# Pair 0 of an attention and mixture-of-experts kernel: its loads on two queues, its row copies on three carriers, and pair 1's rows of q moved ahead of its rows of k

## The chip, the cores and the metric

The kernel runs on one core of one Trainium2 chip. The metric is the device time in microseconds (us). The kernel before took 464.65 us, the median of three runs (463.6 to 465.29). TensorE is called PE in the profile, VectorE is DVE, ScalarE is ACT, GpSimd is POOL, and SyncE, which here only issues DMAs, is SP. "SPq" and "ACTq" are the instruction queues of SP and ACT, at DMA issues.

## The reference, cut to what matters

```python
def _attn_ref(q, k, v, proj):                 # q, k, v: 2 batches x 8 heads x 768 x 64; proj: 64 x 6
    q_bits = (np.einsum('bhsd,dk->bhsk', q, proj) > 0)     # 6 hash bits for each row
    k_bits = (np.einsum('bhsd,dk->bhsk', k, proj) > 0)
    mask = q_bucket[:, :, :, None] == k_bucket[:, :, None, :]
    scores = np.where(mask, scale * q @ k.T, -1e9)
    return softmax(scores) @ v
x = attention output as 1536 rows x 512
logits = x @ w_gate; expert = argmax; each of 8 experts: relu(x @ w1) @ w2, up to 384 rows each
```

Only rows of q and k whose six hash bits agree may attend to each other. The change touches the attention part alone.

## The kernel before, in words

Each engine has its own program, written out by hand, and all synchronisation is by named semaphores (`s.high_ready` and so on). The attention runs over 8 pairs of heads. For a pair, 128 partitions hold two heads of 64 dimensions each.

**Preparing a pair.** q and k are loaded (`q_in`, `k_in`). They come in four units of 384 columns, q twice and then k twice. PE transposes a unit (three transposes, L1098), ACT rounds it to the high part of a two-part number (`prep_high`, L542, counted in `high_ready`), and DVE writes what is left as the low part (`prep_low`, L747, counted in `low_ready`). Both go to `split`, which has four rows of 768 columns: q low, k high, q high, k low. From there the rows of each head are copied to two operand tiles, `lo_hi` and `hi_mask`, six copies of 64 partitions x 2 x 768 in all (three for each head). The lower partitions of `hi_mask` hold the mask rows: PE multiplies the projection with q and k (`hash_bits`, L1108, for pair 0; `whole_bits`, L1119, later on), DVE turns the result into bits (L753; for pairs 1 to 7 also into `mask_rows`, L765), and 24 rows of bits for q and k follow, scaled by 1 or by a large number.

**Pair 0** has nothing to hide behind. Its four units go to four PSUM banks, and the six copies are shared: ACT does two (L614, `hi_mask` of both heads), GpSimd two (L430, `lo_hi` rows 0 to 63), DVE one (L965) and one goes by DMA (L310, semaphore `first_part`). Then DVE and ACT write the mask rows straight into `hi_mask` (L772 and L621). The first scores need head 0's rows (`first_h0`), the second ones need head 1's (`first_h1`, `first_part`).

**Pairs 1 to 7** are prepared while the pair before is worked on: units at steps t = 0, 1, 2 and 4 of its twelve steps, the bits at t = 6 and 7. All six copies go by DMA on SP's queue (`move_parts`, L279), then the masks (`move_masks`, L283 and L285). For pair 1 SP waits first for all four low parts (`low_ready` 8).

**Working on a pair** is twelve steps. Each has scores on PE (L1156), the row maximum on DVE (L780), the exponential on ACT (L550), transposes of the result on PE (L1169) and their copies by ACT and DVE; products with v on PE (L1184) follow. SP's queue is one line of DMA issues in program order: a wait in it holds back all behind it.

These lines show how SP went from pair 0 to pair 1:

```python
            load_q(0, 0)
            load_qk(1, 1)
            ...
            sp.wait_ge(s.low_ready, UNITS)
            dst, src = part_moves(0, 1)[1]
            sp.dma_start(dst, src).then_inc(s.first_part, 16)
            load_v(0, 0)
            load_qk(2, 0)
```

Of the kernel before, what the change touches and what calls it, by code (L numbers as in the profile page):

```python
# [24 lines left out]
P = 128  # L25


def build_program(nc, q, k, v, proj, w_gate, w1, w2, out, capacity):
    fp32 = mybir.dt.float32
    fp32r = mybir.dt.float32r  # L30
    bf16 = mybir.dt.bfloat16
    u32 = mybir.dt.uint32
    ALU = mybir.AluOpType
    ACT = mybir.ActivationFunctionType
    AX = mybir.AxisListType

    B, H, S, D = q.shape
    BITS = proj.shape[1]
# [16 lines left out]
    MASKS0, MASKS1 = 4 * 16, 2 * 16  # L55
    FIRST0, FIRST1 = 7, 6
    NT = N // P
# [28 lines left out]
    with ctx:  # L86
# [99 lines left out]
        def bank(name):  # L186
# [16 lines left out]
            prep_T high_ready low_ready bits_ps bits_sbuf whole_ready masks_done first_h0 first_h1 first_part parts_h0 parts_h1 masks_h0  # L203
            masks_h1 scores_ready max_done bias_ready
            exp_done pT0 pT1 pT0_copied pT1_copied pv_done xT_ready tail_ps gates_ps gates_summed logits_read tail_read sums_ready
# [24 lines left out]
        def part_moves(par, h):  # L230

            own = slice(D * h, D * h + D)
            return [(dst.bitcast(fp32), src.bitcast(fp32)) for dst, src in
                    ((lo_hi[par][0:D, :, h], split[own, 0:2]), (lo_hi[par][D:P, :, h], split[own, 2:4]),
                     (hi_mask[par][0:D, :, h], split[own, 1:3]))]

        def k_mask_moves(par):
# [13 lines left out]
        def _(sp):  # L251
# [17 lines left out]

            load_q(0, 0)  # L270
            load_qk(1, 1)
# [34 lines left out]


            sp.wait_ge(s.low_ready, UNITS)
            dst, src = part_moves(0, 1)[1]
            sp.dma_start(dst, src).then_inc(s.first_part, 16)  # L310
            load_v(0, 0)
# [5 lines left out]
            for b in range(B):  # L317
                for h in range(2):
                    sp.dma_start(wg_in[D * h:D * h + D, b, :, h, :], wg[D * h:D * h + D, :, :]).then_inc(s.const_d, 16)
            sp.wait_ge(s.low_ready, UNITS * 2)  # L320
            move_parts(1, 0)
            move_parts(1, 1)
            sp.wait_ge(s.rows_zeroed, 2)
# [64 lines left out]
        def _(gp):  # L388
# [14 lines left out]
            def zero_rows(par):  # L403
# [7 lines left out]

            gp.iota(e_minus[:], [[1, E]], base=-E, channel_multiplier=0,
                    allow_small_or_imprecise_dtypes=True)
# [12 lines left out]

            gp.wait_ge(s.high_ready, UNITS)
# [13 lines left out]

            for i in range(1, PAIRS):
                whole_rows(i)
# [84 lines left out]
        def _(act):  # L528
            def prep_high(i, u, bank_ps):

                x, cols = u // 2, slice(u % 2 * HALF, (u % 2 + 1) * HALF)
                if u == 0 and bank_ps is prep_ps:
                    if isinstance(i, int) and i == 1:
                        act.wait_ge(s.first_h0, FIRST0)
                        act.wait_ge(s.first_h1, FIRST1)
                        act.wait_ge(s.first_part, 16)
                    else:
                        act.wait_ge(s.parts_h0, i * PARTS - PARTS)
# [65 lines left out]
            for h in range(2):  # L604
                act.dma_start(k_in[:, 0, :, h, :],
                              k_pairs[:, h:h + 1, :].rearrange("p a (j d) -> p (a j) d", j=J)).then_inc(s.k_even, 16)
            for h in range(2):
                act.dma_start(proj_in[D * h:D * h + D, :].rearrange("p (n b) -> p n b", n=2),
                              proj[:, None, :].broadcast_to([D, 2, BITS])).then_inc(s.proj_loaded, 16)
            for u in range(UNITS):  # L610
                prep_high(0, u, first_ps[u])
            act.wait_ge(s.high_ready, UNITS)
            for h in range(2):
                act.activation(hi_mask[0][0:D, :, h], split[D * h:D * h + D, 1:3].bitcast(fp32), ACT.Copy)\  # L614
                    .then_inc((s.first_h0, s.first_h1)[h], 1)
            act.wait_ge(s.rows_zeroed, 1)
# [94 lines left out]
        def _(ve):  # L711
# [7 lines left out]
            ve.wait_ge(s.const_v, 1)  # L719
            ve.wait_ge(s.proj_loaded, 32)  # L720
            for h in range(2):
                last = ve.tensor_copy(proj_w[D * h:D * h + D, 2 * BITS * h:2 * BITS * h + 2 * BITS],
                                      proj_in[D * h:D * h + D, :])
            last.then_inc(s.const_v, 1)

            def bit_offsets():
# [14 lines left out]
                ve.wait_ge(s.vchain, 7)  # L741

            def prep_low(i, u, bank_ps):
# [345 lines left out]
        def _(pe):  # L1089
# [46 lines left out]
            def scores(i, t, par, warm):  # L1136
# [3 lines left out]
                if first and t == 0:  # L1140
                    pe.wait_ge(s.first_h0, FIRST0)
                elif t == 0:
                    pe.wait_ge(s.parts_h0, i * PARTS)
                    pe.wait_ge(s.masks_h0, i * MASKS0)
                elif t == 1:
                    if first:
                        pe.wait_ge(s.first_h1, FIRST1)
                        pe.wait_ge(s.first_part, 16)
# [317 lines left out]
```

## Time and profile before

| what | before |
| --- | --- |
| median of three runs (us) | 464.65 |
| profiled execution, its own time (us) | 463.75 |
| span of the profile (us) | 461.8 |
| PE busy (us, share of the span) | 444.8, 96% |
| DVE, ACT, POOL busy (us) | 331.4, 267.3, 79.0 |
| granted TensorE clock, mean | 1.00 |

The span is the time from the first to the last recorded instruction of the profiled execution; its own time is 1.95 us longer. The rows below name an instruction by line, engine, operation, output <- input and shape; "x4" are four instructions in one row, from the start of the first to the end of the last.

### The profile page before, as it was taken

Reading aid. Unit: us, or ns where it says so; the run is one execution under the profiler, and the core shown is the slowest. Engines: PE = TensorE matmul, PEld = TensorE weight load, DVE = VectorE, ACT = ScalarE, POOL = GpSimd, SP = SyncE. Lnnn points to the kernel's source line nnn. Section 1 sums busy time; section 2 is a strip of 40 time slices with the busy share of each in tenths; the row PEclk is TensorE's granted clock in tenths of the full one; section 3 lists DMA queues with packets and bytes.
Section 4 is the critical chain, followed back from the end, with each engine's and each line's share of the span. In section 5 each row is a group of like instructions: output and inputs, shape, how many; then the busy total and the mean of one; then the engine's idle time right before and its main releaser. Section 6 shows DMA issues by size and latency. Waiting matters only on the chain.

```text
span 461.8 us, 8581 instructions
## 1 busy us (share of the span) xinstructions
PE 444.8 (96%) x2876; PEld 346.2 (75%) x2877; DVE 331.4 (72%) x691; ACT 267.3 (58%) x556; POOL 79.0 (17%) x93
## 2 busy tenths in 40 slices
PE   5898999999999999999999998999999999999995
PEld 2566776776676777767767676989999999989894
DVE  4986878778778777788786772985858585858551
ACT  4875766567567566666687523773737373737340
POOL 8400202103002020030046441001010101010101
PEclk9999999999999999999999999999999999999999
DMA  7666487666966789729762437467575748474300
GB/s 137 139 142 154 97 181 215 143 152 200 194 151 177 163 242 306 191 81 204 216 249 70 184 141 262 169 212 270 170 273 161 280 154 293 143 299 132 130 1 32
DMA packets 58548, 82.10 MB, mean 178 GB/s; under 512 B 29350, under 2 KB 32406, under 8 KB 58520
## 3 DMA queue, kind: packets, MB, share of 16 engines
q1 hardware_dynamic: 54424, 75.03, 57.5%
q0 software_dynamic: 2240, 6.31, 3.5%
q10 hardware_dynamic: 1856, 0.40, 0.4%
q8 instruction: 16, 0.26, 0.2%
q14 instruction: 12, 0.10, 0.1%
HBM read 47.24 MB, written 17.08 MB: 139 GB/s over the span
## 4 chain that ended last, share of the span: by engine, by line
PE 86%; DVE 4%; DMA 3%; SPq 3%; ACT 1%; issue 1%; POOL 1%; POOLq 0%; ACTq 0%; DVEq 0%
PE score_ps L1383 17%; PE score_ps L1397 17%; PE pv_ps L1184 14%; PE score_ps L1156 14%; PE pT_ps L1169 13%; SPq L279 2%; PE prep_ps L1098 2%; PE score_ps L1313 1%; PE prep_ps L1201 1%; PE pT_ps L1369 1%; PE score_ps L1335 1%; PE prep_ps L1202 1%; PE prep_ps L1119 1%; SPq L283 1%; DMA lo_hi<-split 1%
## 5 line engine op out<-in xcount | busy, mean ns | idle before, releaser
L780 DVE TENSOR_REDUCE one_negmax<-score_ps 128x1 f32<-128x768 f32 x96 | 91.1, 949 | 18.8 <-PE score_ps L1156 18.6
L550 ACT ACTIVATE probs<-score_ps,exp_coef 128x768 f32<-128x768 f32 x96 | 95.4, 994 | 3.9 <-DVE exp_coef L783 2.7
L562 ACT ACTIVATE probsT<-pT_ps 128x384 f32<-128x384 f32 x96 | 47.3, 493 | 75.1 <-PE pT_ps L1169 75.0
L1169 PEld LDWEIGHTS pT_ps<-ident,probs 128*128 128x128 f32 x576 | 64.7, 140 | 30.7 <-issue 19.3
L1169 PE MATMUL pT_ps<-ident,probs 128*128 128x128 f32 x576 | 81.2, 277 | 1.2 <-DVE probsT L793 1.1
L1184 PE MATMUL pv_ps<-probsT,v_in 128*64 128x384 f32 x384 | 72.5, 499 | 0.0
L793 DVE COPY probsT<-pT_ps 128x384 f32<-128x384 f32 x96 | 53.2, 554 | 23.7 <-PE pT_ps L1169 22.5
L1156 PE MATMUL score_ps<-hi_mask 128*128 128x384 f32 x192 | 57.6, 381 | 3.0 <-DMA hi_mask<-mask_rows 1.1
L439 POOL TENSOR_TENSOR whole<-split 128x384 f32<-128x384 f32 x28 | 28.0, 999 | 166.1 <-DVE split L747 166.1
L686 ACT ACTIVATE w_hi<-w_raw 128x512 fp32r<-128x512 f32 x56 | 35.0, 626 | 30.9 <-PE score_ps L1397 30.1
L1156 PE MATMUL score_ps<-lo_hi 128*128 128x384 f32 x192 | 49.4, 338 | 0.0
L1184 PEld LDWEIGHTS pv_ps<-probsT,v_in 128*64 128x64 f32 x384 | 23.4, 136 | 28.9 <-issue 27.7
L1397 PE MATMUL score_ps<-w_hi,h_hi 128*128 128x512 f32 x112 | 44.7, 399 | 0.0
L1397 PE MATMUL score_ps<-w_hi,h_lo 128*128 128x512 f32 x112 | 44.3, 395 | 0.0
L1397 PE MATMUL score_ps<-w_lo,h_hi 128*128 128x512 f32 x112 | 44.2, 395 | 0.0
L1044 DVE TENSOR_TENSOR w_lo<-w_raw,w_hi 128x512 fp32r<-128x512 f32 x56 | 38.8, 692 | 4.6
L688 ACT ACTIVATE h_hi<-score_ps 128x256 fp32r<-128x256 f32 x56 | 21.6, 386 | 30.2 <-PE score_ps L1383 30.2
L1156 PEld LDWEIGHTS score_ps<-hi_mask 128*128 128x128 f32 x192 | 28.9, 190 | 11.9 <-ACT probs L550 6.5
L1030 DVE TENSOR_SCALAR y_out<-score_ps,meta 128x512 f32<-128x512 f32 x15 | 11.2, 749 | 34.4 <-PE score_ps L1397 34.4
L1383 PE MATMUL score_ps<-xd_hi,w_lo 128*128 128x256 f32 x224 | 35.8, 282 | 0.0
L482 POOL DMA_INDIRECT out_moe<-y_out,meta x14 | 13.7, 976 | 128.7 <-DVE y_out L1030 103.4
L826 DVE TENSOR_TENSOR w_lo<-w_raw,w_hi 128x512 fp32r<-128x512 f32 x56 | 34.4, 686 | 1.8 <-ACT w_hi L672 1.8
(175 smaller groups left out, 692.2 us busy)
## 6 DMA issues: line engine op xcount, KB each, us to landing
w_raw<-in_moe_w SPq DMA_DIRECT2D x16, 2048.0 KB, 8.6
lo_hi<-split SPq DMA_DIRECT2D x29, 384.0 KB, 7.0
dispatch<-zero_row SPq DMA_DIRECT2D x6, 1028.0 KB, 6.2
hi_mask<-split SPq DMA_DIRECT2D x14, 384.0 KB, 6.9
slots<-dispatch SPq DMA_DIRECT2D x7, 514.0 KB, 3.7
q_in<-in_q SPq DMA_DIRECT2D x32, 96.0 KB, 3.1
v_in<-in_v SPq DMA_DIRECT2D x8, 384.0 KB, 3.5
out_moe<-zero_row SPq DMA_DIRECT2D x6, 512.0 KB, 6.5
```

The lines of the kernel that those rows point to most:

```text
L550: act.activation(probs[:, t % NP, :].rearrange("p (a c) -> p a c", a=2), score_ps[t % 2][:, :, 0:HALF], ACT.Exp, bias=exp_coef[:, t, 1:2], ...
L562: act.activation(probsT[:, j // JH, h, JH:J, (j % JH) * P:(j % JH + 1) * P], pT_ps[1][:, 0:HALF].rearrange("p (a c) -> p a c", a=JH), ACT. ...
L686: act.activation(w2_hi[:, c, :], w2_raw[:, c, :], ACT.Copy).then_inc(s.w2_hi_ready, 1)
L780: ve.tensor_reduce(one_negmax[:, t, 1:2], score_ps[t % 2][:, :, 0:HALF], AX.XY, ALU.max, negate=True).then_inc(s.max_done, 1)
L793: ve.tensor_copy(probsT[:, j // JH, h, 0:JH, (j % JH) * P:(j % JH + 1) * P], pT_ps[0][:, 0:HALF].rearrange("p (a c) -> p a c", a=JH)).then ...
L826: ve.tensor_tensor(w1_lo[:, :, cols], w1_raw[:, :, cols], w1_hi[:, :, cols].bitcast(fp32), ALU.subtract).then_inc(s.w1_lo_ready, 1)
L1044: ve.tensor_tensor(w2_lo[:, c, :], w2_raw[:, c, :], w2_hi[:, c, :].bitcast(fp32), ALU.subtract).then_inc(s.w2_lo_ready, 1)
L1156: last = pe.matmul(score_ps[t % 2][:, half, 0:HALF], rows[par][:, 1 - n, h, j * P:(j + 1) * P], rows[par][:, n, h, half * HALF:(half + 1) ...
L1169: last = pe.transpose(pT_ps[bank_n][:, a * P:(a + 1) * P], probs[:, t % NP, kt * P:(kt + 1) * P], ident[:])
L1184: last = pe.matmul(pv_ps[D * h:D * h + D, 0:HALF], v_in[:, par, h, kt, :], probsT[:, half, h, kt, :], start=(kt == 0), stop=(kt == J - 1))
L1383: last = pe.matmul(h_ps[f % 2][:, 0:SL], wt[:, c, f * P:(f + 1) * P], xt[:, c, :], start=(n == 0), stop=(n == 3 * KC - 1))
L1397: last = pe.matmul(y_ps[st % 2], ht[:, f, slot], wt[:, f, :], start=(n == 0), stop=(n == 3 * FT - 1))
```

## The change

Pair 0's loads of q and k are shared between SP's queue and ACT's: SP issues the first half of q, head 0 of k and the projection; ACT issues the second half of q and head 1 of k. The row copies of pair 0 are cut smaller: ACT now does one of 2 x 768 and two of 768 columns, DVE one of 768, GpSimd its two as before, and SP moves one of 2 x 768 and one of 768, for which it waits on `high_ready` only. DVE's offsets for the bits (`bit_offsets`) are made at the start. PE multiplies the high parts with the projection as soon as those are there, and the low parts later. GpSimd makes four small constants and a copy after pair 1's `whole_rows`. For pair 1 the six DMAs of 2 x 768 columns become twelve of 768: six for q, after the low parts of q (`low_ready` 6), and six for k, after `low_ready` 8; ACT (before it overwrites `split` for pair 2) and PE (before pair 1's scores) wait for the new semaphore `pair1_q` too.

```diff
-    FIRST0, FIRST1 = 7, 6
+    FIRST0, FIRST1 = 8, 6
...
+        def q_part_moves(par, h):
+            own = slice(D * h, D * h + D)
+            return [(dst.bitcast(fp32), src.bitcast(fp32)) for dst, src in
+                    ((lo_hi[par][0:D, 0, h], split[own, 0]), (lo_hi[par][D:P, 0, h], split[own, 2]),
+                     (hi_mask[par][0:D, 1, h], split[own, 2]))]
+
+        def k_part_moves(par, h):
+            own = slice(D * h, D * h + D)
+            return [(dst.bitcast(fp32), src.bitcast(fp32)) for dst, src in
+                    ((lo_hi[par][0:D, 1, h], split[own, 1]), (lo_hi[par][D:P, 1, h], split[own, 3]),
+                     (hi_mask[par][0:D, 0, h], split[own, 1]))]
...
-            load_q(0, 0)
+            for h in range(2):
+                sp.dma_start(q_in[:, 0, 0:JH, h, :],
+                             q_pairs[:, h:h + 1, 0, :].rearrange("p a (j d) -> p (a j) d", j=JH)).then_inc(s.q_even, 16)
+            sp.dma_start(k_in[:, 0, :, 0, :],
+                         k_pairs[:, 0:1, :].rearrange("p a (j d) -> p (a j) d", j=J)).then_inc(s.k_even, 16)
+            for h in range(2):
+                sp.dma_start(proj_in[D * h:D * h + D, :].rearrange("p (n b) -> p n b", n=2),
+                             proj[:, None, :].broadcast_to([D, 2, BITS])).then_inc(s.proj_loaded, 16)
             load_qk(1, 1)
...
+            sp.wait_ge(s.high_ready, UNITS)
+            dst, src = part_moves(0, 1)[2]
+            sp.dma_start(dst, src).then_inc(s.first_part, 16)
+            sp.dma_start(lo_hi[0][D:P, 0, 1].bitcast(fp32), split[D:P, 2].bitcast(fp32)).then_inc(s.first_part, 16)
             sp.wait_ge(s.low_ready, UNITS)
-            dst, src = part_moves(0, 1)[1]
-            sp.dma_start(dst, src).then_inc(s.first_part, 16)
...
+            sp.wait_ge(s.low_ready, UNITS + 2)
+            for h in range(2):
+                for dst, src in q_part_moves(1, h):
+                    sp.dma_start(dst, src).then_inc(s.pair1_q, 16)
             sp.wait_ge(s.low_ready, UNITS * 2)
-            move_parts(1, 0)
-            move_parts(1, 1)
+            for h in range(2):
+                for dst, src in k_part_moves(1, h):
+                    sp.dma_start(dst, src).then_inc((s.parts_h0, s.parts_h1)[h], 16)
...
             for h in range(2):
-                act.dma_start(k_in[:, 0, :, h, :],
-                              k_pairs[:, h:h + 1, :].rearrange("p a (j d) -> p (a j) d", j=J)).then_inc(s.k_even, 16)
-            for h in range(2):
-                act.dma_start(proj_in[D * h:D * h + D, :].rearrange("p (n b) -> p n b", n=2),
-                              proj[:, None, :].broadcast_to([D, 2, BITS])).then_inc(s.proj_loaded, 16)
+                act.dma_start(q_in[:, 0, JH:J, h, :],
+                              q_pairs[:, h:h + 1, 1, :].rearrange("p a (j d) -> p (a j) d", j=JH)).then_inc(s.q_even, 16)
+            act.dma_start(k_in[:, 0, :, 1, :],
+                          k_pairs[:, 1:2, :].rearrange("p a (j d) -> p (a j) d", j=J)).then_inc(s.k_even, 16)
...
             act.wait_ge(s.high_ready, UNITS)
-            for h in range(2):
-                act.activation(hi_mask[0][0:D, :, h], split[D * h:D * h + D, 1:3].bitcast(fp32), ACT.Copy)\
-                    .then_inc((s.first_h0, s.first_h1)[h], 1)
+            act.activation(hi_mask[0][0:D, :, 0], split[0:D, 1:3].bitcast(fp32), ACT.Copy).then_inc(s.first_h0, 1)
+            act.activation(lo_hi[0][D:P, 0, 0], split[0:D, 2].bitcast(fp32), ACT.Copy).then_inc(s.first_h0, 1)
+            act.wait_ge(s.low_ready, UNITS)
+            act.activation(lo_hi[0][D:P, 1, 1], split[D:P, 3].bitcast(fp32), ACT.Copy).then_inc(s.first_h1, 1)
...
             ve.wait_ge(s.low_ready, UNITS)
-            ve.tensor_copy(lo_hi[0][D:P, :, 0], split[0:D, 2:4].bitcast(fp32)).then_inc(s.first_h0, 1)
-            bit_offsets()
+            ve.tensor_copy(lo_hi[0][D:P, 1, 0], split[0:D, 3].bitcast(fp32)).then_inc(s.first_h0, 1)
             bits(0)
...
             pe.wait_ge(s.const_v, 2)
+            pe.wait_ge(s.high_ready, UNITS)
+            hash_bits(0)
             pe.wait_ge(s.low_ready, UNITS)
-            for part in range(2):
-                hash_bits(part)
+            hash_bits(1)
             warm_up(score_ps[0][:, 0, :], 2)
```

The order on SP's queue, from pair 0's copies to pair 1's masks, before (L279 are pair 1's six copies, L283 the masks; what a row waits for stands in brackets):

```order
L310 DMA lo_hi<-split 64x2x768 [waits low_ready]
L274 DMA v_in<-in_v 128x2x384
L255 DMA q_in<-in_q 128x3x64 x4
L262 DMA k_in<-in_k 128x6x64 x2
L319 DMA wg_in<-in_moe_w_gate 64x4x8 [waits const_g,const_v]
L319 DMA wg_in<-in_moe_w_gate 64x4x8 x3
L279 DMA lo_hi<-split 64x2x768 [waits low_ready]
L279 DMA lo_hi<-split 64x2x768
L279 DMA hi_mask<-split 64x2x768
L279 DMA lo_hi<-split 64x2x768 x2
L279 DMA hi_mask<-split 64x2x768
L283 DMA hi_mask<-mask_rows 24x2x384 [waits masks_done,rows_zeroed]
```

The same place of SP's queue in the changed kernel (L329 and L330 are pair 0's two copies, L344 pair 1's q, L348 its k, L302 the masks):

```order
L329 DMA hi_mask<-split 64x2x768 [waits high_ready]
L330 DMA lo_hi<-split 64x768
L293 DMA v_in<-in_v 128x2x384 [waits low_ready]
L267 DMA q_in<-in_q 128x3x64 x4
L274 DMA k_in<-in_k 128x6x64 x2
...
L344 DMA hi_mask<-split 64x768
L344 DMA lo_hi<-split 64x768 x2
L344 DMA hi_mask<-split 64x768
L348 DMA lo_hi<-split 64x768 [waits low_ready]
L348 DMA lo_hi<-split 64x768
...
L302 DMA hi_mask<-mask_rows 24x2x384 [waits masks_done,rows_zeroed]
```

So pair 0's copies stand ahead of the wait for the low parts, and half of pair 1's copies ahead of the wait for k.

ACT's program between the four high parts of pair 0 and the first high part of pair 1, before:

```order
L542 ACTIVATE split<-score_ps 128x384 [waits prep_T] x4
L614 ACTIVATE hi_mask<-split 64x2x768 [waits high_ready]
L614 ACTIVATE hi_mask<-split 64x2x768
L621 ACTIVATE hi_mask<-bits 24x384 [waits bits_sbuf,rows_zeroed]
L621 ACTIVATE hi_mask<-bits 24x384 x3
```

The same place in the changed kernel:

```order
L570 ACTIVATE split<-score_ps 128x384 [waits prep_T] x4
L640 ACTIVATE hi_mask<-split 64x2x768 [waits high_ready]
L641 ACTIVATE lo_hi<-split 64x768
L643 ACTIVATE lo_hi<-split 64x768 [waits low_ready]
L649 ACTIVATE hi_mask<-bits 24x384 [waits bits_sbuf,rows_zeroed]
L649 ACTIVATE hi_mask<-bits 24x384 x3
```

One wide copy has become two narrow ones, and the second of those waits for DVE's low parts.

## Rows read from the trace of the kernel before

**Rows 1.** Busy times of one stretch: length, PE, PEld, DVE, ACT, POOL, clock, DMA share, GB/s

```profile
39.00:75.00 36.00, 34.91 (x237) 25.21 (x237) 26.82 (x54) 22.88 (x49) 4.41 (x5) 1.00 0.60 135
```

**Rows 2.** PE's waits in the first 60 us: total, times, longest

```profile
PE score_ps L1156 <- DMA hi_mask<-mask_rows: 1.1, 1, 1.1
PE score_ps L1156 <- ACT hi_mask L621: 0.7, 1, 0.7
```

**Rows 3.** Timeline to the first scores: start, us, instruction, idle before

```profile
2.87 3.78 PE L1093 MATMUL score_ps<-zero_row,ident 128*128 128x512 f32 x4 [2.87 <-POOL identb L401]
2.87 5.36 POOL L405 MEMSET hi_mask<- 64x3072 f32 x2
...
6.90 1.55 DVE L722 COPY proj_w<-proj_in 64x12 f32<-64x12 f32 x2 [5.56 <-DMA proj_in<-in_proj]
...
7.11 1.31 PE L1098 MATMUL score_ps<-ident,q_in 128*128 128x128 f32 x6 [0.46 <-DMA q_in<-in_q]
...
8.26 0.82 PE L1098 MATMUL score_ps<-ident,k_in 128*128 128x128 f32 x6
...
8.57 1.95 DVE L747 SCALAR_TENSOR_TENSOR split<-score_ps,split 128x384 fp32r<-128x384 f32 x4
...
9.75 2.99 ACT L614 ACTIVATE hi_mask<-split 64x1536 fp32r<-64x1536 f32 x2
9.84 3.60 POOL L430 CAST lo_hi<-split 64x1536 fp32r<-64x1536 f32 x2 [0.74 <-ACT split L542]
...
10.56 1.56 DVE L965 CAST lo_hi<-split 64x1536 fp32r<-64x1536 f32 x1
...
10.67 1.50 PE L1108 MATMUL prep_ps<-split,proj_w 128*32 128x384 f32 x16 [1.59 <-DVE split L747]
...
12.98 0.62 DVE L753 TENSOR_SCALAR bits<-prep_ps,bit_off 128x384 f32<-128x384 f32 x1
...
13.63 1.73 DVE L772 TENSOR_SCALAR hi_mask<-bits,head_rows 24x384 fp32r<-24x384 f32 x4
13.69 2.15 ACT L621 ACTIVATE hi_mask<-bits 24x384 fp32r<-24x384 f32 x4 [0.95 <-DVE bits L753]
```

**Rows 4.** The eight loads of q_in issued in 0 to 8 us: issue to landing

```profile
DMA to landing us min/median/max: 3.0/3.6/4.6
```

**Rows 5.** The two loads of proj_in: from issue to landing

```profile
DMA to landing us min/median/max: 3.9/3.9/4.0
```

**Rows 6.** The chain of waits: pair 0's one copy by DMA, issue to landing

```profile
10.55 4.09 DMA lo_hi<-split
```

**Rows 7.** Timeline after the first scores: PE, SP and DVE

```profile
14.80 0.62 PE L1156 MATMUL score_ps<-hi_mask 128*128 128x384 f32 x2 [0.72 <-ACT hi_mask L621]
...
15.89 0.62 PE L1156 MATMUL score_ps<-hi_mask 128*128 128x384 f32 x2
...
16.95 2.60 SPq L319 DMA_DIRECT2D wg_in<-in_moe_w_gate  x4
...
18.62 0.56 DVE L747 SCALAR_TENSOR_TENSOR split<-prep_ps,split 128x384 fp32r<-128x384 f32 x1
```

**Rows 8.** The chain of waits from pair 1's copies to its first scores

```profile
25.37 0.62 SPq L279
...
30.22 1.99 SPq L279
...
34.25 1.88 SPq L283
...
38.81 1.99 DMA hi_mask<-mask_rows
```

**Rows 9.** Timeline around the start of pair 1: DVE, PE and GpSimd

```profile
31.81 0.42 DVE L765 TENSOR_SCALAR mask_rows<-bits,mask_scale 128x384 fp32r<-128x384 f32 x1
...
41.05 0.59 PE L1156 MATMUL score_ps<-hi_mask 128*128 128x384 f32 x2 [1.09 <-DMA hi_mask<-mask_rows]
...
44.31 0.99 POOL L439 TENSOR_TENSOR whole<-split 128x384 f32<-128x384 f32 x1 [17.89 <-DVE split L747]
```

More of the change, by code:

```diff
@@ L203, in build_program @@
             prep_T high_ready low_ready bits_ps bits_sbuf whole_ready masks_done first_h0 first_h1 first_part parts_h0 parts_h1 masks_h0
-            masks_h1 scores_ready max_done bias_ready
+            masks_h1 pair1_q scores_ready max_done bias_ready
             exp_done pT0 pT1 pT0_copied pT1_copied pv_done xT_ready tail_ps gates_ps gates_summed logits_read tail_read sums_ready
@@ L410, in _, with whole_rows @@
             zero_rows(1)
+            gp.wait_ge(s.high_ready, UNITS)
+            gp.wait_ge(s.low_ready, 2)
+            for h in range(2):
+                gp.tensor_copy(lo_hi[0][0:D, :, h], split[D * h:D * h + D, 0:2].bitcast(fp32))\
+                    .then_inc((s.first_h0, s.first_h1)[h], 1)
+            def whole_rows(i):
+                gp.wait_ge(s.bits_ps, i)
+                for u in range(UNITS):
+                    x, cols = u // 2, slice(u % 2 * HALF, (u % 2 + 1) * HALF)
+                    gp.wait_ge(s.low_ready, i * UNITS + u + 1)
+                    gp.tensor_tensor(whole[:, x, cols], split[:, HIGH[x], cols].bitcast(fp32),
+                                     split[:, LOW[x], cols].bitcast(fp32), ALU.add).then_inc(s.whole_ready, 1)
+            whole_rows(1)
             gp.iota(e_minus[:], [[1, E]], base=-E, channel_multiplier=0,
@@ L425, in _ @@
             gp.wait_ge(s.const_g, 6)
-            gp.wait_ge(s.high_ready, UNITS)
-            gp.wait_ge(s.low_ready, 2)
-            for h in range(2):
-                gp.tensor_copy(lo_hi[0][0:D, :, h], split[D * h:D * h + D, 0:2].bitcast(fp32))\
-                    .then_inc((s.first_h0, s.first_h1)[h], 1)
-            def whole_rows(i):
-                gp.wait_ge(s.bits_ps, i)
-                for u in range(UNITS):
-                    x, cols = u // 2, slice(u % 2 * HALF, (u % 2 + 1) * HALF)
-                    gp.wait_ge(s.low_ready, i * UNITS + u + 1)
-                    gp.tensor_tensor(whole[:, x, cols], split[:, HIGH[x], cols].bitcast(fp32),
-                                     split[:, LOW[x], cols].bitcast(fp32), ALU.add).then_inc(s.whole_ready, 1)
-            for i in range(1, PAIRS):
+            for i in range(2, PAIRS):
                 whole_rows(i)
@@ L535, in prep_high @@
                         act.wait_ge(s.first_h1, FIRST1)
-                        act.wait_ge(s.first_part, 16)
+                        act.wait_ge(s.first_part, 32)
                     else:
+                        if isinstance(i, int) and i == 2:
+                            act.wait_ge(s.pair1_q, 2 * PARTS)
                         act.wait_ge(s.parts_h0, i * PARTS - PARTS)
@@ L612, in _ @@
             act.wait_ge(s.high_ready, UNITS)
-            for h in range(2):
-                act.activation(hi_mask[0][0:D, :, h], split[D * h:D * h + D, 1:3].bitcast(fp32), ACT.Copy)\
-                    .then_inc((s.first_h0, s.first_h1)[h], 1)
+            act.activation(hi_mask[0][0:D, :, 0], split[0:D, 1:3].bitcast(fp32), ACT.Copy).then_inc(s.first_h0, 1)
+            act.activation(lo_hi[0][D:P, 0, 0], split[0:D, 2].bitcast(fp32), ACT.Copy).then_inc(s.first_h0, 1)
+            act.wait_ge(s.low_ready, UNITS)
+            act.activation(lo_hi[0][D:P, 1, 1], split[D:P, 3].bitcast(fp32), ACT.Copy).then_inc(s.first_h1, 1)
             act.wait_ge(s.rows_zeroed, 1)
@@ L719, in _ @@
             ve.wait_ge(s.const_v, 1)
[L720 to L724, printed above, removed]
             def bit_offsets():
@@ L741, in bit_offsets @@
                 ve.wait_ge(s.vchain, 7)
+            bit_offsets()
+            ve.wait_ge(s.proj_loaded, 32)
+            for h in range(2):
+                last = ve.tensor_copy(proj_w[D * h:D * h + D, 2 * BITS * h:2 * BITS * h + 2 * BITS],
+                                      proj_in[D * h:D * h + D, :])
+            last.then_inc(s.const_v, 1)
             def prep_low(i, u, bank_ps):
@@ L1142, in scores @@
                 elif t == 0:
+                    if isinstance(i, int) and i == 1:
+                        pe.wait_ge(s.pair1_q, 2 * PARTS)
                     pe.wait_ge(s.parts_h0, i * PARTS)
@@ L1147, in scores @@
                         pe.wait_ge(s.first_h1, FIRST1)
-                        pe.wait_ge(s.first_part, 16)
+                        pe.wait_ge(s.first_part, 32)
                     else:
```

## The prediction

> **What bounds the kernel now.** The busy times by stretch come first, because they say where time can be won at all. From pair 1 on PE is the bound: it is busy for 34.91 of 36 us from 39 to 75 us [rows 1], and the missing 1.09 us are the gap before pair 1's scores [rows 9]. The granted clock is 1.00 there, the upper of the two levels (2.4 GHz). Nothing in the change takes work from PE, so what can be won lies before 41 us. PE's waits name two places there: 0.7 us at pair 0's first scores, for ACT's mask rows, and 1.1 us at pair 1's first scores, for mask rows that come by DMA [rows 2]. The first figure is small only because a warm-up stands before it; the timeline shows the whole start, in which nearly every engine works for 14.8 us on a chain of single steps [rows 3, 7]. The chain of waits then shows what stands before pair 1: SP's issues from 25.37 to 38.8 us, and a landing at 40.8 [rows 8]. PE had been idle for 1.09 us when its scores began at 41.05 [rows 9]. That is the reader's map: a start of 14.80 us and a gap of 1.09 us, with 420 us behind them, which moves as a block.
>
> **The start, part by part.**
>
> *Loads on two queues.* The transposes of q began at 7.11, after PE had been idle for 0.46 us; its warm-up ended at 6.65 (2.87 + 3.78) [rows 3]. So earlier loads can win 0.46 us and no more. Before, q's fourth load was the fourth issue on SP; now both queues have q's loads as their first two. A q load took 3.0 to 4.6 us from issue to landing [rows 4], an SP issue about 0.65 (four in 2.60) [rows 7]. The second begins near 1.5, so q is there by 4.5 to 6.1, and the warm-up sets the start, near 6.67. How much arrives at the end of ACT's four high parts (9.75, where its copies begin)? Six transposes of q took 1.31 us and six of k 0.82 [rows 3]: early ones are slower. If all twelve went at q's rate, 0.49 us would be lost and the 0.44 used up (-0.05); if the fast rate comes as early, all 0.44 arrive. I take 0.2, the middle.
>
> *The projection comes later.* It moves from ACT's third and fourth issues to SP's fourth and fifth, about 0.65 to 0.8 us later. It took 3.9 to 4.0 us to land [rows 5], so it lands near 7.6 instead of 6.9. DVE's two copies of it began at 6.90 and ended at 8.45, though each is only 64 x 12; the end lies just behind the end of GpSimd's memset at 8.23 (2.87 + 5.36) [rows 3]. A landing before 8.2 therefore costs nothing. With the worst landing of the loads, 4.6 us, it would be 8.4 and DVE's low parts would begin about 0.25 late, which has cover (below). The Trainium skill, page SBUF — State Buffer, section on who interferes with whom, says that a copy of DVE that uses both ports waits for the whole of a GpSimd instruction that holds the shared ports; the trace agrees, with the copies ending 0.2 us after the memset. By that rule the memset, which the change leaves alone, keeps the low parts from starting before about 8.45, so DVE's chain could win 0.1 us and not 0.46.
>
> *Bits earlier.* DVE's low parts end at 10.52 (8.57 + 1.95), its copy of 1536 columns ended at 12.12, the offsets filled the time to 12.98, and the bits ended at 13.60; ACT waited 0.95 us for them [rows 3]. Now the copy has half the columns (0.8 us, to 11.35), the offsets are made while DVE waits for the projection, and half of the sixteen hash products (1.50 us) run ahead of the low parts, so that the last end near 11.4 and not 12.17. The bits end near 12.05, 1.55 us earlier.
>
> *ACT's copies.* Before: two of 1536 columns, 2.99 us, then the wait, then mask rows from 13.69, four in 2.15 (0.54 each) [rows 3]. Now one of 1536 (1.50) and two of 768. No row shows such a copy: 384 columns take 0.54 and 1536 take 1.50, which a straight line makes 0.86; the bounds are 0.54, if width cost nothing here, and 1.50, if it cost all. Sum 1.50 + 0.86 + 0.86 = 3.22, from 9.55 (9.75 - 0.2) to 12.77. That is later than the bits (12.05), so ACT becomes the gate. Two mask rows of head 0 end at 13.85, and the first scores begin near 13.9 instead of 14.80: **0.9 us**. Bounds: 1.5 a copy gives -0.4, 0.54 gives 1.5; the first is unlikely, as the line has two points of this same engine. If DVE were 0.7 late it would still be hidden behind ACT. DVE's mask rows of head 0 (half of 1.73) end near 12.95. GpSimd's two copies end near 13.2 (13.44 before), ahead of the second scores.
>
> *SP's two copies for head 1.* They are issued at 9.55 and 10.2, where one was issued at 10.55 and took 4.09 us to land [rows 6]. SP must first finish eleven loads, which at 0.65 to 0.72 each is near 8.6. The second is half as wide but stands behind the first: 10.2 + 4.09 = 14.3. The second scores began 1.09 us after the first (15.89) [rows 7], so they want it at 15.0. Cover 0.7 us. If it is gone, each late tenth costs a tenth.
>
> *GpSimd's constants.* They filled time before its copies, which waited 0.74 us for ACT anyway [rows 3], and go into an idle stretch of 17.89 us [rows 9]: nothing either way; about 0.9 us if that cover were gone. The new waits of ACT and PE on pair 1's q are passed before pair 1's k is there: nothing.
>
> **The gap before pair 1.** Six copies of 1536 columns were issued in series, 2.0 us each once the queue was full (1.99) [rows 8], and pair 1's masks stood behind them. 2.0 us for 384 KB makes 1.0 us for 192 KB. SP is free after its last gate loads, near 19.6 (16.95 + 2.60) [rows 7], perhaps 20.0 with the added copy, and the low parts of q are ready at 19.18 (18.62 + 0.56) less 0.9. So q's six go from 20 to 26, and k's six from 26 to 32. DVE has pair 1's mask rows at 32.23 (31.81 + 0.42) less 0.9 [rows 9], so SP comes to them at 32 without a wait; the four masks for head 0 took 6.5 us from 34.25 to 40.80 behind full queues [rows 8]. Even by that they land at 38.5. PE ended its work before pair 1 at 39.96 (41.05 - 1.09) and will at 39.06. The wait goes: **1.09 us**. Behind it PE is the bound, so the rest follows at once.
>
> **Sum.** 0.9 + 1.09 = 2.0 us. The profiled execution took 463.75 us, 0.90 below the median of the three runs; 463.75 - 2.0 = 461.75, and by the same step the median becomes 462.65.
>
> **The rivals.**
>
> *Head 1's copies land late.* In pair 1 the same copies stood in a full queue, and the masks behind them took until 40.80. If pair 1's q and k loads, now issued 0.7 us later, are still in the way, the copies land 1 to 2.5 us after 15.0 less the cover, and 0.5 to 1.8 us of the gain at the start go: total 0.2 to 1.5, time near 463.8. Against it: 4.09 us included 384 KB of data, and the queue had run dry before it.
>
> *ACT or the transposes give nothing back.* Copies at 1.3 us each or slow transposes leave a start like before: 1.09 alone, 463.55.
>
> *The masks stay last.* Then only 0.9 comes, 463.75. For it: the masks land with 0.5 us to spare if they are as slow as before. Against: their queue is no longer full of 384 KB copies when they are issued.
>
> *A copy costs by the piece, not by its bytes.* Twelve copies at 2.0 us each take until 44, and the masks, 6.5 us more, come at 50.5: 11.4 us behind 39.06, so the total is 0.9 - 11.4 + 1.09 = 9.4 us slower, 474. In general the masks come at 20 + 12p + 6.5, so the wait is back at p = 1.05 and the kernel is slower than before from p = 1.2 on (with the masks at their slow 6.5 us). The four gate loads of 8 KB at 0.65 us each speak against a price by the piece; nothing between 8 and 384 KB stands in a full queue here. The Trainium skill, page DMA: Bandwidth & Descriptors, gives every transfer about 2 us of fixed time beside its bytes, and the section on bandwidth asks for large ones. Read as a price of each in turn, the sum by it would be that slow case; by the rows, in which copies follow each other at 1.99 us and each still takes far longer to land, the fixed part of one lies beside the data of the next.
>
> **How the numbers follow.** The forecast, 461.9 to 463.2 us, has 0.68. A larger gain, as ACT's copies are cheap, 461.3, has 0.06. Late copies 0.10, no gain at the start 0.06, masks last 0.04: these three lie within 0.3% (1.4 us), which is about what a measurement here can tell from no change. Price by the piece 0.03, anything slower otherwise 0.03. So faster 0.74, same 0.20, slower 0.06. The range takes in the cheap copies and most of the late cases: 461.3 to 464.2.
>
> **What the profile of the changed kernel would show.** q transposes near 6.67 with PE idle only a few hundredths; ACT's copies from about 9.5; the bits ending near 12.0, and ACT's mask rows following its own copy without a wait; first scores at 13.9, second at 15.0 without a wait for DMA; pair 1's twelve copies about 1.0 us apart; PE without a DMA wait at pair 1, near 39.1. The prediction is wrong if the second scores wait for head 1's copies, if ACT's narrow copies cost over a microsecond, or if the masks still end the chain before pair 1.

## The result, and the profile after

The changed kernel takes 461.28 us (median of six runs, 461.12 to 461.66); the kernel before takes 463.70 us over six runs (463.41 to 465.29), of which the three shown ahead were the first. The ratio is 0.994 [0.9925, 0.9955]; the brackets hold the 95% interval. Measured again later, beside the kernel before, it took 461.22 us (461.18 to 461.39) against 463.69: 0.9941 [0.9924, 0.9958]. That is 2.42 and 2.47 us; 2.0 were forecast. The forecast was 462.65 us in a range from 461.3 to 464.2: the time lies 1.37 us below the forecast and 0.02 us below the range.

From pair 1 on PE no longer misses anything. The stretch that answers to [rows 1] is again 36 us, from 1.45 us ahead of pair 1's scores (2.05 us ahead there; length, PE, PEld, DVE, ACT, POOL, clock, DMA share, GB/s):

```profile
37.00:73.00 36.00, 36.00 (x243) 25.34 (x239) 27.81 (x57) 22.76 (x49) 4.81 (x5) 1.00 0.59 135
```

The timeline to the second scores, which answers to [rows 3] (start, us, instruction, idle before); the warm-up ahead of it is as before:

```profile
2.88 5.36 POOL L431 MEMSET hi_mask<- 64x3072 f32 x2
6.45 1.48 PE L1126 MATMUL score_ps<-ident,q_in 128*128 128x128 f32 x6
7.73 0.98 PE L1126 MATMUL score_ps<-ident,k_in 128*128 128x128 f32 x6
7.74 0.71 DVE L768 COPY proj_w<-proj_in 64x12 f32<-64x12 f32 x2 [4.71 <-DMA proj_in<-in_proj]
8.48 1.95 DVE L776 SCALAR_TENSOR_TENSOR split<-score_ps,split 128x384 fp32r<-128x384 f32 x4
9.32 1.49 ACT L640 ACTIVATE hi_mask<-split 64x1536 fp32r<-64x1536 f32 x1
9.66 3.20 POOL L441 CAST lo_hi<-split 64x1536 fp32r<-64x1536 f32 x2 [1.43 <-DVE split L776]
10.46 1.07 DVE L994 CAST lo_hi<-split 64x768 fp32r<-64x768 f32 x1
10.48 0.85 PE L1136 MATMUL prep_ps<-split,proj_w 128*32 128x384 f32 x8 [0.20 <-DVE split L776]
10.83 0.84 ACT L641 ACTIVATE lo_hi<-split 64x768 fp32r<-64x768 f32 x1
11.57 0.62 DVE L782 TENSOR_SCALAR bits<-prep_ps,bit_off 128x384 f32<-128x384 f32 x1
11.70 0.84 ACT L643 ACTIVATE lo_hi<-split 64x768 fp32r<-64x768 f32 x1
12.22 2.19 DVE L801 TENSOR_SCALAR hi_mask<-bits,head_rows 24x384 fp32r<-24x384 f32 x4
12.45 2.13 ACT L649 ACTIVATE hi_mask<-bits 24x384 fp32r<-24x384 f32 x4
13.58 0.61 PE L1186 MATMUL score_ps<-hi_mask 128*128 128x384 f32 x2 [0.33 <-DVE hi_mask L801]
...
14.63 0.62 PE L1186 MATMUL score_ps<-hi_mask 128*128 128x384 f32 x2
```

The reader sees the chain of [rows 3], shorter: ACT's copies from 9.32, with no pause between its last copy (12.54) and its mask rows; the bits ending at 12.19; first scores at 13.58 instead of 14.80. PE waited 0.33 us for them, and for DVE: its first mask row took 0.85 us and ended 0.2 us behind GpSimd's second cast (12.86). The chain has the two rows of head 0:

```profile
12.22 0.85 DVE hi_mask L801
13.11 0.42 DVE hi_mask L801
```

SP's two copies for head 1 went at 9.32 and 10.01 and took 3.9 and 4.3 us to land, the second at 14.3, ahead of the second scores at 14.63. SP's queue around pair 1, and then PE (answering to [rows 8] and [rows 9]):

```profile
19.21 1.25 SPq L344 DMA_DIRECT2D lo_hi<-split  x2
20.50 0.60 SPq L344 DMA_DIRECT2D hi_mask<-split  x1
21.14 1.57 SPq L344 DMA_DIRECT2D lo_hi<-split  x2
22.75 0.76 SPq L344 DMA_DIRECT2D hi_mask<-split  x1
24.12 1.35 SPq L348 DMA_DIRECT2D lo_hi<-split  x2
25.52 1.03 SPq L348 DMA_DIRECT2D hi_mask<-split  x1
26.59 1.24 SPq L348 DMA_DIRECT2D lo_hi<-split  x2
27.87 0.60 SPq L348 DMA_DIRECT2D hi_mask<-split  x1
31.05 3.47 SPq L302 DMA_DIRECT2D hi_mask<-mask_rows  x4
```

The copies are 0.72 us apart on average, and after the last one SP stands idle from 28.47 to 31.05: the masks now wait for DVE's mask rows and no longer for the queue.

```profile
37.82 0.88 PE L1199 MATMUL pT_ps<-ident,probs 128*128 128x128 f32 x6
38.45 0.59 PE L1186 MATMUL score_ps<-hi_mask 128*128 128x384 f32 x2
```

Pair 1's scores begin 0.25 us before the transposes ahead of them end (38.70); with the wait of [rows 9] nothing could overlap. From first scores to pair 1's scores it was 26.25 us before (14.80 to 41.05) and is 24.87 now. So the profiles put 1.22 us on the start and 1.38 on the gap.

The second profile of the same kernel differs in the start alone: its k transposes took longer, ACT's copies began at 9.64, and the first scores waited for ACT.

```profile
7.72 1.36 PE L1126 MATMUL score_ps<-ident,k_in 128*128 128x128 f32 x6
9.64 1.49 ACT L640 ACTIVATE hi_mask<-split 64x1536 fp32r<-64x1536 f32 x1
13.86 0.62 PE L1186 MATMUL score_ps<-hi_mask 128*128 128x384 f32 x2 [0.61 <-ACT hi_mask L649]
```

### The profile page after: what moved, and what is told of

Read it like the earlier page. It is cut to its first block, busy times and chain, and to the rows that moved or that the text cites. A ratio compares the mean times of both kernels' runs of the same rounds, so it can differ in the third digit from the quotient of the medians.

```text
span 459.3 us, 8589 instructions
## 1 busy us (share of the span) xinstructions
PE 445.0 (97%) x2876; PEld 346.6 (75%) x2877; DVE 330.4 (72%) x691; ACT 267.5 (58%) x557; POOL 79.0 (17%) x93
## 4 chain that ended last, share of the span: by engine, by line
PE 89%; DVE 5%; ACT 2%; issue 1%; DMA 1%; POOL 1%; POOLq 0%; ACTq 0%; DVEq 0%
PE score_ps L1414 17%; PE score_ps L1428 17%; PE pv_ps L1214 15%; PE score_ps L1186 14%; PE pT_ps L1199 14%; PE prep_ps L1126 2%; PE score_ps L1344 1%; PE prep_ps L1231 1%; PE pT_ps L1400 1%; PE score_ps L1366 1%; PE prep_ps L1232 1%; DVE one_negmax L809 1%; PE prep_ps L1147 1%; ACT probs L578 1%; DVE split L776 1%
```

## The experiments

Each ratio is against the kernel before, measured beside it on the same chip; the medians of the kernel before lay between 463.41 and 463.97 us. The 95% intervals are 0.9 to 1.9 us wide, so steps of a few tenths are read from the profiles, of which each version has one (the changed kernel two). Only the copies of 32 x 2 x 768 and the last version below were measured beside the changed kernel itself; the other comparisons with it are across chips.

**The gap alone, and the start alone.** The kernel before with the change's part for pair 1 (q's six narrow copies early, k's six after them, the semaphore `pair1_q`):

> The kernel before with the pair 1 part of the change alone (six moves of q after the low parts of q, six of k later). Theory A, the two parts add up and each has its own place: the start stays at 14.80 us, PE's wait of 1.09 us for pair 1's mask rows goes, and with the overlap that the wait had also cost (0.25 us) pair 1's scores begin about 1.3 us earlier; time 1.1 to 1.4 us below before (ratio about 0.997). Rival B, the gap closed only because the start was faster: pair 1's scores still wait for the masks, gain under 0.3 us.

462.93 us (462.37 to 464.6, 12 runs), 0.9979 [0.9963, 0.9995]; no wait for mask rows. In its profile the first scores come at 15.20, in a slower start than the 14.80 expected, and pair 1's 24.87 us after them. And the changed kernel with pair 1's copies as before:

```diff
-            sp.wait_ge(s.low_ready, UNITS + 2)
-            ... six q_part_moves(1, h) -> pair1_q
             sp.wait_ge(s.low_ready, UNITS * 2)
-            ... six k_part_moves(1, h)
+            move_parts(1, 0)
+            move_parts(1, 1)
```

> The changed kernel with pair 1's six wide moves after all low parts, as before: the start's part alone. Theory A: first scores at 13.58 us, the moves and masks of pair 1 shift with them, the wait of about 1.1 us stays, pair 1 begins near 39.8, and the time is 1.1 to 1.3 us below before (ratio about 0.9974). Rival C, the masks have a time of their own by SP's queue: pair 1 still begins near 41, gain under 0.3 us.

462.54 us (462.22 to 464.27, 12 runs), 0.9966 [0.9951, 0.9982]; first scores at 13.58, pair 1's at 39.69 behind the old wait. The two medians are 1.04 and 1.43 us below before, 2.47 together, as much as the whole change: within the spread the two parts add up.

```profile
24.12 1.27 SPq L298 DMA_DIRECT2D lo_hi<-split  x2
25.43 1.44 SPq L298 DMA_DIRECT2D hi_mask<-split  x1
26.91 4.05 SPq L298 DMA_DIRECT2D lo_hi<-split  x2
31.01 1.92 SPq L298 DMA_DIRECT2D hi_mask<-split  x1
33.03 5.17 SPq L302 DMA_DIRECT2D hi_mask<-mask_rows  x4
...
39.69 0.59 PE L1177 MATMUL score_ps<-hi_mask 128*128 128x384 f32 x2 [0.97 <-DMA hi_mask<-mask_rows]
```

The start's 1.2 us have moved the copies from 25.37 [rows 8] to 24.12; from the fourth on the wide copies cost about 2.0 us each as before, so the wait stays.

**The loads alone**, given to the kernel before, and taken out of the changed one (its first loads as before):

> The kernel before with only pair 0's loads over two queues. Theory A, DVE's two copies of the projection are held until GpSimd's memset ends (8.23 us), so DVE's low parts begin near 8.48 against 8.57 and the bits, the gate in this version, come 0.1 us earlier: gain 0.1 us, no change that can be measured. Rival D, the transposes that begin 0.46 us earlier carry the whole chain with them: first scores near 14.35, gain 0.4 us.

464.16 us (12 runs), 0.9996 [0.9982, 1.0009]: nothing. The low parts began at 8.49, behind the memset, as theory A has it. But the profile does not show the loads by themselves:

```profile
10.59 2.79 PE L1114 MATMUL prep_ps<-split,proj_w 128*32 128x384 f32 x16 [2.15 <-DVE split L753]
15.34 0.62 PE L1162 MATMUL score_ps<-hi_mask 128*128 128x384 f32 x2
```

The sixteen hash products took 2.79 us instead of 1.50, and the first scores came at 15.34. A gain of a tenth or two can lie under that.

> The changed kernel with pair 0's loads issued as before. Theory A: ACT's copies begin at 9.75 again and end near 12.97, the first scores come near 14.0, so it is 0.4 us slower than the changed kernel. Rival E, DVE's chain (low parts, copy, bits, mask rows) is the gate and hardly depends on the loads: first scores near 13.65, within 0.1 us of the changed kernel.

461.47 us (461.23 to 462.61, 6 runs), 0.9944 [0.9924, 0.9965]. By the medians the loads are worth about 0.2 us, by the means 0.5 (461.80 against 461.3), as two of the six runs took 462.6. The profile is of one of these two, so it does not decide between the theories.

**Early or narrow?** The changed kernel with all twelve narrow copies behind `low_ready` 8:

```diff
-            sp.wait_ge(s.low_ready, UNITS + 2)
+            sp.wait_ge(s.low_ready, UNITS * 2)
             for h in range(2):
                 for dst, src in q_part_moves(1, h):
```

> The changed kernel with all twelve narrow moves after pair 1's last low part. Theory A, a move in a full queue costs by its bytes: twelve of 192 KB take as long as six of 384 KB, the masks land as with six late moves, PE waits about 1.0 us at pair 1, time near 462.5 as with the start's part alone. Rival F, a move costs by the piece too: PE waits 2 us or more, time 463.5 or above.

461.45 us (461.1 to 461.52, 4 runs), 0.9953 [0.9938, 0.9967]. Both theories fell: no wait, although nothing starts early.

```profile
24.12 1.15 SPq L344 DMA_DIRECT2D lo_hi<-split  x2
...
32.90 0.61 SPq L348 DMA_DIRECT2D hi_mask<-split  x1
33.61 3.47 SPq L302 DMA_DIRECT2D hi_mask<-mask_rows  x4
```

This kernel and the one with six wide copies both issue from 24.12 on. The masks begin a little later here (33.61 against 33.03), but four of them take 3.47 us instead of 5.17, as no queue holds them up. From 26 to 34 us the DMA engines were busy throughout in both, and moved 228 GB/s here against 206. The same cut in the kernel before (narrow and late, with the semaphore `pair1_q` and q's copies ahead of k's, as in the change):

> The kernel before with pair 1's six wide moves cut into twelve narrow ones, in the same place (after the last low part). Theory L, the gap before pair 1 closes because narrow moves run through faster, and not because half of them start earlier: the third mask issue comes about 1.1 us earlier against the first scores, PE does not wait for DMA at pair 1, time about 1.0 us below before, like the version with the moves of q early (462.9). Theory M, moving q early is what counts, and twelve late moves helped only with the faster start: PE still waits about 1 us, no gain.

462.53 us (10 runs), 0.9979 [0.9967, 0.9991]. That is 0.9 us below before, and the ratio is that of the whole part for pair 1. The profile lists no wait for mask rows, but its scores come later against the transposes ahead of them than in the changed kernel. First the changed kernel with all twelve late, then this one:

```profile
37.83 0.88 PE L1199 MATMUL pT_ps<-ident,probs 128*128 128x128 f32 x6
38.58 0.59 PE L1186 MATMUL score_ps<-hi_mask 128*128 128x384 f32 x2
```
```profile
38.91 0.88 PE L1190 MATMUL pT_ps<-ident,probs 128*128 128x128 f32 x6
39.91 0.58 PE L1177 MATMUL score_ps<-hi_mask 128*128 128x384 f32 x2
```

This table has the time from the first scores to pair 1's scores (us):

| pair 1's copies | in the kernel before | in the changed kernel |
| --- | --- | --- |
| six wide, late | 26.25 | 26.11 |
| twelve narrow, late | 25.28 | 25.01 |
| twelve narrow, q's early | 24.87 | 24.87 |

The first scores of the two kernels just shown were at 13.57 and 14.63. Their late copies still set the start of pair 1, by an estimate: the fourth mask issue began at 36.34 and 37.65, and by [rows 8] and [rows 9] it takes 1.99 us to land and 0.25 more to the scores, which gives 38.6 and 39.9. So the cut brings 0.97 of 1.38 us in the kernel before and 1.10 of 1.24 in the changed one. The early start brings the rest, 0.41 and 0.14. Early copies without the narrow cut were not run, as each wide copy holds rows of q and of k.

**Which cut?** Twelve late copies of the same 192 KB, once as 64 partitions x 2 x 384, once as 32 x 2 x 768:

```diff
+            pieces = [(dst[:, :, c:c + HALF], src[:, :, c:c + HALF])
+                      for h in range(2) for dst, src in part_moves(1, h) for c in (0, HALF)]
```
```diff
+            pieces = [(dst[p:p + D // 2], src[p:p + D // 2])
+                      for h in range(2) for dst, src in part_moves(1, h) for p in (0, D // 2)]
```

> The changed kernel with twelve late moves again, but each of 64 x 2 x 384 instead of 64 x 768: the same 192 KB, with rows of 1536 bytes instead of 3072. If the size of a move sets the pace, the mask rows land as with twelve moves of 64 x 768 and pair 1 begins near 38.6. If the long unbroken row sets it, the pace is that of the wide moves (2.0 us for 384 KB) or slower and PE waits 1 us or more, pair 1 near 39.7 or later.

> The changed kernel with its twelve copies for pair 1 cut another way: 32 partitions x 2 x 768 columns each, again 192 KB, all after the fourth low part. Each partition again moves two rows, but rows of 3072 bytes as in the 64 x 768 copies; copies of 64 x 2 x 384 (rows of 1536 bytes) ran about 1 us apart, those of 64 x 768 0.78 us apart. Theory M (two rows for each partition cost the time): about 1 us apart, PE waits about 1 us for the mask rows, pair 1's scores near 39.7, time 0.9 to 1.1 us above the changed kernel in this call. Theory N (the length of the row costs it): the twelve issues take about 9.4 us, no wait for the mask rows, scores near 38.5, time within 0.2 us of the changed kernel.

462.36 us (10 runs), 0.9979 [0.9969, 0.9988], and 462.14 us (8 runs), 0.996 [0.9945, 0.9975], the latter 0.92 above the changed kernel measured beside it. Both bring the wait back, the second with rows as long as those of the quick copies:

```profile
24.14 2.76 SPq L345 DMA_DIRECT2D lo_hi<-split  x4
...
32.72 1.93 SPq L345 DMA_DIRECT2D hi_mask<-split  x2
34.74 3.44 SPq L302 DMA_DIRECT2D hi_mask<-mask_rows  x4
...
39.68 0.58 PE L1183 MATMUL score_ps<-hi_mask 128*128 128x384 f32 x2 [0.93 <-DMA hi_mask<-mask_rows]
```

Their twelve issues take 10.5 us (24.14 to 34.65), against 9.4 for the 64 x 768 copies (24.12 to 33.51), and from 26 to 34 us the DMA engines moved 208 and 209 GB/s, not 228. So neither the size of a copy nor their number does it: the copies with one row per partition ran quicker than copies of equal bytes with two. Whether the one row is the reason is open. In a two-row copy the rows also lie apart in the target tile, and the order differs: the 64 x 768 copies take three from head 0's partitions and three from head 1's in turn, all the others six pieces (or three wide copies) of each head in a row. No run had the one cut in the other's order.

**The bits as before** (offsets late, all hash products after the low parts):

> The changed kernel with the offsets for the bits after DVE's copy again and the hash products unsplit. DVE's chain becomes the gate: bits from 12.4 to 13.0, ACT's two mask rows end near 14.1, first scores near 14.2 instead of 13.58: 0.6 us slower than the changed kernel (461.9). If ACT's own copies were the gate, as the prediction had it, the loss is 0.3 us or less.

461.86 us (6 runs), 0.997 [0.9957, 0.9982]; bits from 12.52, first scores at 14.35. That is 0.77 us later than in the changed kernel's first profile and 0.49 later than in its second. **The sharing of the copies as before:**

> The changed kernel with pair 0's row copies shared as before (ACT two wide, DVE one wide, SP one wide after the low parts). DVE's wide copy waits for GpSimd's first copy (to 11.1) and ends near 11.95, the bits near 12.6; its mask rows then wait for GpSimd's second copy (to about 13.4): first scores near 14.1, 0.5 us slower than the changed kernel. If GpSimd's copies don't hold DVE's, the wide copy ends near 12.0 all the same, but the mask rows of head 0 end near 13.45: first scores near 13.75, 0.2 us slower.

461.8 us (6 runs), 0.9967 [0.9955, 0.998]; first scores at 13.97, 0.39 and 0.11 later, behind DVE, whose wide copy held the bits until 11.97:

```profile
10.46 1.47 DVE L991 CAST lo_hi<-split 64x1536 fp32r<-64x1536 f32 x1
11.97 0.62 DVE L779 TENSOR_SCALAR bits<-prep_ps,bit_off 128x384 f32<-128x384 f32 x1
13.97 0.62 PE L1183 MATMUL score_ps<-hi_mask 128*128 128x384 f32 x2 [0.72 <-DVE hi_mask L798]
```

**Beyond the change.** GpSimd's second zero fill after `whole_rows(1)`:

> The changed kernel with GpSimd's second memset (2.65 us, for pair 1) after pair 1's whole rows. Theory G, that memset held DVE's copies of the projection until 8.24 us: they now take 0.17 us each, DVE's low parts begin near 8.1 instead of 8.48 and end near 10.1, GpSimd's first copy begins near 9.35; the first scores stay near 13.5, since ACT's chain ends there: time within 0.15 us of the changed kernel (461.3). Rival H, the copies are slow for another reason: the first one still takes over 0.5 us.

```profile
2.88 2.65 POOL L431 MEMSET hi_mask<- 64x3072 f32 x1
7.75 0.35 DVE L769 COPY proj_w<-proj_in 64x12 f32<-64x12 f32 x2 [4.73 <-DMA proj_in<-in_proj]
13.51 0.62 PE L1187 MATMUL score_ps<-hi_mask 128*128 128x384 f32 x2 [0.60 <-ACT hi_mask L650]
```

461.16 us (460.4 to 461.33, 6 runs), 0.9943 [0.9931, 0.9956]. The projection's copies take 0.35 us instead of 0.71, and DVE's low parts and bits come 0.35 and 0.28 us earlier; the first scores, now behind ACT, gain 0.07. Two more steps on top, ACT's third copy to DVE, and then a shorter warm-up:

> As the kernel with the later memset, and ACT's third copy (lo_hi of head 1, 768 columns) given to DVE between its mask rows of head 0 and head 1. Theory A, ACT's chain and DVE's mask rows end together in the changed kernel (13.52 and 13.53): with both relieved the first scores come near 13.2 and the time falls by 0.3 us, to about 461.0. Rival I, the second scores, which now wait for DVE's copy and four more steps, become the gate: no gain.

> As the kernel in which DVE takes one copy, with one product of warm-up instead of two at the start, and DVE's copies of the projection between the low parts of q and of k. Theory J, the warm-up (to 6.65 us) holds the transposes, whose q is there at 5.6: they begin near 5.7, and the first scores come near 12.4 to 12.8: time 0.6 to 0.9 us below the changed kernel, near 460.5. Rival K, PE's clock rises later for it, and the slower transposes and hash products take the gain back: no gain or a loss up to 1 us.

461.6 us, 0.9953 [0.9941, 0.9965], and 461.29 us, 0.9947 [0.9935, 0.9958] (6 runs each). In the one, the first scores came at 13.23, but the second at 14.70, behind DVE's mask rows for head 1 (the profile is of one of its two quicker runs, 461.02). In the other the transposes began at 5.31, but all twelve took 3.1 us and the hash products 2.79, so the first scores came at 13.77. The later fill alone, beside the changed kernel:

> The changed kernel once more, beside the kernel before on the same chip, so that the whole effect has a ratio from one call. The first six runs of each gave 461.28 against 463.70; the parts added up to 2.47 us. Expected 461.2 against 463.6. A theory by which the first comparison was lucky would give less than 2.0 us.

> The changed kernel with GpSimd's second zero fill later, once more, now beside the changed kernel itself. Theory G (the fill holds DVE's projection copies until 8.24 us, and without it the low parts begin 0.35 us earlier, of which ACT's copies let through under 0.1 us): first scores near 13.5, time 0.1 to 0.3 us below the changed kernel. Rival: nothing is left of it, as the difference so far (461.16 against 461.28) is inside the spread.

460.95 us (460.61 to 461.54) against 461.22: the best version, by 0.27 us. The two ranges overlap (0.9936 [0.9918, 0.9954] and 0.9941 [0.9924, 0.9958]), so this gain is likely, not shown.

## Why the prediction was right or wrong

Two steps of the prediction failed. The first is the base that the gain was taken from (0.95 us of the miss). The second is the size of the gain: 0.9 + 1.09 = 2.0 us, where 2.42 were measured (0.42 us). The start, put at 0.9, gave 1.22 by the first profile and 1.43 by the medians; the gap, put at 1.09, gave 1.38 by the profile and 1.04 by the medians.

- **The base, wrong: the larger part of the miss.** The sum gave 461.75 against the profiled execution's 463.75; "by the same step", 0.90, it was lifted to the median of the three runs shown. Over six runs the median of before is 463.70: the profiled execution was typical and the median of three was not. That step is 0.95 of the 1.37 us. Over all measurements, 23 of 84 runs of the kernel before were above 464.3 us and none of 12 of the changed one was above 461.7. The kernel with the old loads had two of six near 462.6; one was profiled, and there the twelve transposes ran slowly (1.54 and 1.49 us) and the first scores came at 14.87. A late start thus explains that run. That the new loads remove such runs is not shown: the kernel with the changed start alone has them too, and two of its twelve runs, unprofiled, were near 464.25, 1.7 us above its median.
- **Loads, right in kind.** The warm-up sets the start; the q transposes follow it (6.45 in the row, 6.65 in the chain). The six of q ran slowly (1.48 us), and ACT's copies began at 9.32 in one profile and 9.64 in the other, around the 9.55 forecast.
- **Projection and memset, right.** The copies ended 0.2 us behind the memset, and with half the memset moved they took 0.35 us and no longer waited. The Trainium skill, page SBUF — State Buffer, section on who interferes with whom, has that hold; the runs agree. The loads alone gained nothing that could be measured, in a profile with slow hash products.
- **Bits and ACT's copies, right.** Bits ended at 12.19 (12.05 forecast), the copies took 1.49 + 0.84 + 0.84 (1.50 + 0.86 + 0.86). Both parts carry the gain: 0.49 to 0.77 us hang on the bits, 0.11 to 0.39 on the sharing, by the two profiles of the changed kernel.
- **The gate, half right.** The first scores were forecast behind ACT at 13.9: so they were in the second profile (13.86). In the first they came at 13.58, as ACT began earlier, and DVE held them: its mask rows ended at 13.53 and not at 12.95, since the first waited out GpSimd's cast. The forecast had seen that hold at the memset and left it out here; it had called DVE hidden up to 0.7 us late, and DVE came 0.58 late while ACT came 0.33 early (13.52). By the profiles the start is worth 0.94 to 1.22 us, by the medians of the start alone 1.43; the term 0.9 was at the low end or too small.
- **Head 1's copies, right**: 14.3 forecast, 14.3 found. The second scores waited for no DMA, but the cover was 0.3 us and not 0.7, since they came at 14.63.
- **The gap, right in its end; wrong in the price of a copy.** The wait went. The forecast priced a copy by its bytes alone (1.0 us for 192 KB), so that only an early start could help. In the run, copies of 64 x 768 stood 0.72 us apart, and SP waited for the mask rows instead of coming to them at 32. Late copies of this cut closed most of the gap, while late copies of the same bytes with two rows per partition kept the wait. By the forecast's price every cut of late copies lands the masks at one time; with 64 x 768 they were issued more than a microsecond sooner than with the other cuts (33.61 against 34.74). The early start itself was worth 0.14 us here and 0.41 in the kernel before. That it would have sufficed even with slower copies is an estimate: at the 0.88 us of the two-row cuts (10.5 / 12), k's six from 24.12 end near 29.4, ahead of the masks at 31.05. By the profile the term 1.09 was also too small: without the wait the scores overlap the end of the transposes, by 0.25 us, and the stretch from the first scores to pair 1's is 1.38 us shorter (24.87 against 26.25).
- **The rivals.** Price by the piece: excluded, with twelve narrow copies the masks landed sooner than with six wide ones. Head 1 late, masks last, no gain at the start: none came. The fixed 2 us that the prediction took from the Trainium skill, page DMA: Bandwidth & Descriptors, section on the anatomy of one DMA, are measured there on transfers issued from GpSimd; here SP issued twelve 0.72 us apart, and each landed 2.7 to 5.2 us after its issue, beside the others. The larger gain (461.3) was named for cheap ACT copies; they were not cheap, that the time came out there is luck. Nor does 461.3 follow from the terms: cheap copies were to give 1.5 us, and 1.5 + 1.09 = 2.6 us below 464.65 is 462.05.

## What to carry to other kernels

Make the sum against the profiled execution and check the median of few runs against it before shifting to it: here that one step cost 0.95 us, more than twice what the terms of the gain were off. Where a queue of copies inside SBUF stands before a wait, try cutting each so that every partition moves one unbroken row; here equal bytes in two other cuts gave nothing, though the order of the copies differed too. When engines share a late start, look at which instruction of DVE meets a GpSimd instruction: the hold recurs at each meeting.

## What the runs showed of the hardware

- Copies within SBUF of 192 KB each, twelve in a row: 9.4 us as 64 x 768; 10.5 us as 64 x 2 x 384 and as 32 x 2 x 768 (in another order). The DMA engines, busy throughout, moved 228 GB/s in the first and 208 and 209 in the others, from 26 to 34 us.
- DVE instructions that met a GpSimd instruction ended 0.2 us or more behind it: the projection copy (memset to 8.24, end 8.45), the narrow cast (1.07 us beside a cast of GpSimd; 0.56 for the same shape where DVE took ACT's copy, at 13.21 behind GpSimd's casts), the mask row (0.85 against 0.41). GpSimd's two casts took 3.60 us beside a wide copy of DVE and 3.20 beside a narrow one.
- PE's first products vary by execution at the same place: k's six transposes 0.82 to 1.54 us, sixteen hash products 1.50 to 2.79. In the kernel with the loads alone PE had idled 2.15 us before the hash products, they took 2.79 us, and the granted clock over the 4 us was 0.65, between the two levels of 1.2 and 2.4 GHz. In the kernel with narrow late copies and the old start, PE had idled 2.01 us and they took 1.50. In the one with a short warm-up the clock read 1.00, and from start to end they took 2.79 as well.

```profile
9.40:13.40 4.00, 2.81 (x17) 0.78 (x17) 3.28 (x11) 2.61 (x2) 3.54 (x2) 0.65 0.73 150
```
